# The exponential of a chunked softmax by ScalarE, chunk by chunk from the bank, from couple 5 on

**Trace summary.** How to read it: one execution, slowest core, us unless ns; L and a number is a source line. 1 busy time by engine, 2 the same in 40 slices (tenths; PEclk the granted TensorE clock), 3 DMA queues, 4 the chain that set the end, 5 groups by cost and what they waited for, 6 DMA issues and landing times.

```text
span 1406.9 us, 25104 instructions
## 1 busy us (share of the span) xinstructions
PE 1371.1 (97%) x9888; PEld 1200.3 (85%) x9888; DVE 954.5 (68%) x1310; ACT 627.2 (45%) x1132; POOL 486.8 (35%) x502
## 2 busy tenths in 40 slices
PE   7999999999999899999999999999999999999998
PEld 5778878788788888888887888888999999999998
DVE  7776866865845555553278787777887767777774
ACT  5754432423311245444366565665653333333332
POOL 2123222112111134155273020201148766666652
PEclk9999999999999999999999999999999999999999
DMA  7575755555445689865135433434597344444431
GB/s 273 207 255 189 246 189 189 194 188 195 158 165 172 230 284 411 335 207 187 60 135 190 152 140 115 165 123 150 214 360 271 116 135 135 135 136 135 136 127 54
DMA packets 101733, 262.22 MB, mean 186 GB/s; under 512 B 10224, under 2 KB 17392, under 8 KB 97904
## 3 DMA queue, kind: packets, MB, share of 16 engines
q1 hardware_dynamic: 95712, 207.14, 42.3%
q10 hardware_dynamic: 5904, 53.48, 10.7%
HBM read 160.96 MB, written 99.61 MB: 185 GB/s over the span
## 4 chain that ended last, share of the span: by engine, by line
PE 57%; DVE 4%; DMA 4%; POOL 1%; issue 1%; ACT 1%; DVEq 0%; SPq 0%; ACTq 0%; POOLq 0%
PE bank L835 19%; PE bank L839 19%; PE bank L836 19%; DVE pos L1783 2%; DMA ab_dram<-ga_w 1%; DMA g_raw<-g_dram 1%; DMA g_half<-pos 1%; DVE g_hl L1497 1%; DVE gt L1740 1%; DMA yb<-y_dram 0%; DMA g_dram<-pos 0%; ACT pos L1395 0%; POOL g_sum L811 0%; ACT gt L1396 0%; POOL g_sum L812 0%
## 5 line engine op out<-in xcount | busy, mean ns | idle before, releaser
L835 PE MATMUL bank<-wo,g_hl 128*128 128x256 f32 x1008 | 285.6, 283 | 2.0 <-DVE g_hl L1497 1.0
L836 PE MATMUL bank<-wo,g_hl 128*128 128x256 f32 x1008 | 285.2, 283 | 0.0
L839 PE MATMUL bank<-wo,g_hl 128*128 128x256 f32 x1008 | 285.2, 283 | 0.0
L835 PEld LDWEIGHTS bank<-wo,g_hl 128*128 128x128 f32 x1008 | 193.5, 192 | 2.8 <-issue 1.4
L836 PEld LDWEIGHTS bank<-wo,g_hl 128*128 128x128 f32 x1008 | 193.5, 192 | 0.0
L839 PEld LDWEIGHTS bank<-wo,g_hl 128*128 128x128 f32 x1008 | 193.5, 192 | 0.0
L1497 DVE TENSOR_TENSOR g_hl<-g_raw,g_hl 128x256 fp32r<-128x256 f32 (+1 forms) x144 | 120.0, 873 | 100.1 <-ACT g_hl L1417 100.1
L835 PE MATMUL bank<-yop,wop 128*128 128x512 f32 x448 | 174.8, 390 | 1.0 <-DVE gt L1740 0.8
L1740 DVE TENSOR_TENSOR gt<-bank,gt 128x512 f32<-128x512 f32 (+1 forms) x200 | 122.7, 631 | 76.5 <-PE bank L839 71.9
L839 PE MATMUL bank<-yop,wop 128*128 128x512 f32 x448 | 174.3, 389 | 0.0
L836 PE MATMUL bank<-yop,wop 128*128 128x512 f32 x448 | 174.3, 389 | 0.0
(11 more groups left out here) (164 smaller groups left out, 3036.0 us busy)
## 6 DMA issues: line engine op xcount, KB each, us to landing
g_dram<-pos SPq DMA_DIRECT2D x128, 256.0 KB, 2.5
g_raw<-g_dram SPq DMA_DIRECT2D x64, 512.0 KB, 4.2
wab_ring<-wab_dram ACTq DMA_DIRECT2D x16, 1792.0 KB, 8.8
qk<-qkv SPq DMA_DIRECT2D x36, 512.0 KB, 5.5
ab_raw<-ab_dram SPq DMA_DIRECT2D x72, 256.0 KB, 4.3
wo_dram<-wo_made SPq DMA_DIRECT2D x16, 896.0 KB, 8.2
wo<-wo_dram ACTq DMA_DIRECT2D x16, 896.0 KB, 7.6
yb<-y_dram SPq DMA_DIRECT2D x21, 512.0 KB, 5.4
```

What stands on the lines that cost most here:

```text
L835: nc.tensor.matmul(dst, stat(HI), mov(HI), start=first, stop=False, skip_group_check=onto)
L836: nc.tensor.matmul(dst, stat(LO), mov(HI), start=False, stop=False, skip_group_check=onto)
L839: return nc.tensor.matmul(dst, stat(HI), mov(LO), start=False, stop=last, skip_group_check=onto)
```

**Timings so far.**

| what | value |
|---|---|
| time, median of 3 runs | 1407.91 us (1407.1 to 1413.48) |
| profiled execution, its own time | 1409.01 us |
| profiled execution, span | 1406.9 us |
| TensorE busy | 1371.1 us (97%) |
| VectorE busy | 954.5 us (68%) |
| ScalarE busy | 627.2 us (45%) |
| GpSimd busy | 486.8 us (35%) |
| granted TensorE clock, mean | 0.996 |

**Reference program.**

```
# attention in chunks of 64 tokens: batch 8, heads 8, sequence 576, head size 64
scores = (1 / sqrt(64)) * q_c @ k_c.T             # 64 x 64 for each chunk
scores = scores - max(scores, axis=-1)
attn = exp(scores); attn = attn / (sum(attn, -1) + 1e-9)
x = (attn @ v_c)  laid out as tokens x model      # 4608 x 512
y = ((x @ w1) * (x @ w2)) @ w3 @ w_out            # hidden width 1024, then 512
h = y @ w_in                                      # 2048 wide
out = (max(h, 0) + alpha * min(h, 0)) @ w_out2    # 4608 x 512
```

**Change tried.** For pieces 10 to 35 (couples 5 to 17) VectorE no longer writes the shifted scores into the tile `soft`. It writes the maximum times -1/8 into a small tile of 8 columns, and ScalarE reads the scores from the bank, 64 columns (one chunk) at a time, with that column as bias, and writes the exponential into `soft`. The wait for the transposes of four pieces before moves from VectorE to ScalarE; VectorE waits for the exponential of two pieces before, ahead of writing the small tile. Pieces 0 to 9 are as they were.

```diff
+    BY_CHUNK = 2 * PROLOGUE_COUPLES + 2
...
+        row_neg = [at(f"row_neg{i}", 206.6875 + 0.125 * i, [CH]) for i in range(2)]
...
+            def exp_by_chunk(n):
+
+                i = n % 2
+                act.wait_ge(shifted_ready, n + 1)
+                act.wait_ge(transposed, n - 3)
+                for j in range(CH):
+                    last = nc.scalar.activation(soft[n % 4][:, j, :], bank_s(n, i)[:, D * j:D * j + D], ACT.Exp,
+                                                bias=row_neg[i][:, j:j + 1], scale=SCALE)
+                last.then_inc(exp_ready, 1)
+
             def exp(n):
+                if n >= BY_CHUNK:
+                    exp_by_chunk(n)
+                    return
                 one = soft[n % 4][:, :, :]
                 act.wait_ge(shifted_ready, n + 1)
                 nc.scalar.activation(one, one, ACT.Exp, scale=SCALE).then_inc(exp_ready, 1)
...
                 nc.vector.tensor_reduce(row_max[i][:, :], s3, AX_X, ALU.max).then_inc(max_ready, 1)
                 dve.wait_ge(max_ready, n + 1)
+                if n >= BY_CHUNK:
+
+                    dve.wait_ge(exp_ready, n - 1)
+                    nc.vector.tensor_scalar(row_neg[i][:, :], row_max[i][:, :], -SCALE, None, ALU.mult).then_inc(shifted_ready, 1)
+                    return
                 if n >= 4:
                     dve.wait_ge(transposed, n - 3)
                 nc.vector.tensor_tensor(soft[n % 4][:, :, :], s3, over_keys(row_max[i]), ALU.subtract).then_inc(shifted_ready, 1)
```

**Predicted.** TensorE was taken to set the end, with VectorE's saving counting only at three turns: 1407.9 - 3.1 gives 1404.8, stated as 1405 us, range 1402 to 1409, with 0.89 for within 0.5%.

**Effect.** Run time stayed within half a per cent, down by 0.28%.

The changed kernel takes 1405.68 us (median of 16 runs, 1403.7 to 1408.75), the kernel before, run beside it, 1409.75 us (16 runs, 1406.4 to 1413.48). The ratio is 0.9972, with a 95% interval of 0.9963 to 0.9982: 2.5 to 5.2 us less on 1409.75, 3.9 us in the middle. The profiled execution has a span of 1404.2 us.

The account below looks back on a forecast made before the run.

Parts of the forecast that it names:

- TensorE sets the end here, so only its waits can be won: Middle of the bilinear stage, 125 to 400 us: TensorE's listed waits total about 7.5 us, so a few microseconds at most return.
- VectorE saves 0.52 us for each piece, 1.04 us per couple: Softmax on VectorE: a 691 ns subtraction becomes a multiplication near 171 ns, 26 times, 13.5 us in all.
- That saving counts only at the turns, 3 x 1.0 = 3.1 us: Three turns between token blocks, 1.4 us of wait each: 1.04 us less VectorE work returns about 1 us at each.
- ScalarE's eight short exponentials: ScalarE, each softmax piece: eight take 1.6 to 2.2 us, some 1.3 us more each time, 34 us in all, mostly hidden.
- The way to the other side: Every couple: ScalarE's longer block delays copies and casts, TensorE waits 0.6 us, 13 x 0.6 = 8 us, 1416 us; slower 0.05.
- The sum, 1407.9 - 3.1: Whole kernel: start time 1407.9 us less 3.1 us at the three turns gives 1404.8, stated as 1405 us.

**Why the prediction was right.**

The main cause: at the three turns between blocks of tokens VectorE has no gap of more than 0.1 us and TensorE waits for it. The one couple (two pieces of softmax) that falls into each turn has two subtractions of 691 ns, which become two multiplications of 172 ns, and that takes 1.0 us off VectorE's list. By the starts of the same matmuls in both kernels TensorE gained 1.01, 0.97 and 1.03 us there and nothing between them (0.00 us), 3.0 us in all; the kernel went from 1409.75 to 1405.68 us, ratio 0.9972 (0.9963 to 0.9982).

**TensorE sets the end here, so only its waits can be won.** Right. In 125 to 400 us TensorE's waits on VectorE's last sum of a step fell from 4.3 to 2.1 us, with three of them as before, the longest 1.44 us before and 0.72 after.

**VectorE saves 0.52 us for each piece, 1.04 us per couple.** Right. A multiplication of 8 columns took 172 ns where the subtraction had taken 691. At the middle turn the first operation behind it starts 0.08 us later and not 0.61, and VectorE's list from the first maximum to the last sum was 9.01 us and not 10.01. The 13.5 us that this makes for all 26 pieces cannot be read from the busy time of the whole span, which fell by 11.0 us: up to 400 us it fell by 12.5, and behind that, where both kernels do the same, it was 1.5 us more.

**That saving counts only at the turns, 3 x 1.0 = 3.1 us.** Right in size, 3.0 us, and shown from both sides. With only the three couples of the turns made by chunk the kernel took 1405.36 us, ratio 0.9963 (0.9949 to 0.9978); with only the ten others it took 1409.67 us, ratio 1.0006 (0.9989 to 1.0023). A further 0.94 us taken off VectorE at each turn (row sums over 8 of 64 keys) gave 0.9 us more at each, 1403.87 us in all. So what a turn is worth goes with VectorE's list, about one for one, as long as TensorE still waits; the second step used the wait up. The wait on the last sum alone understates it: it fell by 0.72 us while TensorE gained 1.0. The rest, 0.26 to 0.28 us, lies shortly ahead, at a weight load that had waited for VectorE's low part of an operand; such a wait stands among the weight loads' rows and not the matmuls', and after the change it is gone. The kernel before, weight loads in the timeline of the middle turn:

```profile
269.07 0.19 PEld L835 LDWEIGHTS bank<-xop,wab_even 128*128 128x128 f32 x1 [0.41 <-DVE xop L1497]
```

"Only" was a little too strong. Ahead of the first turn one wait of TensorE for ScalarE's copy, which the prediction had counted among the waits and given no part in the gain, fell from 0.69 to 0.25 us near 137 us. It fell in all three kernels with couples 5 to 7 made by chunk from the bank (0.44 to 0.47 us gained) and in neither of the two without (0.23 and 0.31 us lost). The wait scatters by itself: with only the couples of the turns by chunk, where up to this copy the program is that of before, it was 1.02 us and not 0.69; but it was 0.25 us each time with couples 5 to 7 by chunk. Ahead of the copies, in order of time, GpSimd multiplies the softmax, for which it waits for VectorE's inverse of the row sums, then goes without a pause to its sums of weights, and ScalarE's cast, which stands ahead of the copies in its list, waits for the last of these sums (with only the couples of the turns by chunk GpSimd waited 0.28 us for the load of these weights as well). In the kernel before:

```profile
128.06 1.04 POOL L698 TENSOR_TENSOR soft<-soft,row_inv 128x512 f32<-128x512 f32 x1 [0.56 <-DVE row_inv L1527]
...
133.40 1.05 ACT L1171 CAST wab_even<-wab_sum_late 128x1024 fp32r<-128x1024 f32 x1 [2.64 <-POOL wab_sum_late L707]
```

So VectorE's shorter list can bring this chain forward; with ScalarE's eight instructions alone the wait did not fall, but the chain was not tested by itself.

**ScalarE's eight short exponentials take 1.6 to 2.2 us for a piece, by an estimate of 0.2 to 0.27 us each, and are hidden.** Right. Blocks of eight took 1.74 and 1.82 us, 0.22 to 0.23 us each. ScalarE was busy 28.4 us more over the span, where the prediction had 34: its 1.3 us more for each piece was a little high, 28.4 / 26 is 1.1 us. With the shift left on VectorE and only the exponential cut in eight the kernel took 1409.94 us, ratio 1.0006 (0.9992 to 1.002), though ScalarE's blocks doubled from 0.63 to 1.28 us. At their full length, from the bank with the bias, they cost nothing in the ten couples away from the turns either (1409.67 us). At the middle turn the exponential ended 1.8 us ahead of the row sum that reads it. The Trainium skill (ScalarE: Activation LUTs, "What ACT_TABLE_LOAD costs") gives an exponential with fixed bias and scale 186 ns plus 0.833 ns a column and one with a bias column about 280 ns plus the same, with 93 ns of overlap between neighbours. By an estimate from these figures that is 239 and 333 ns for 64 columns; the records here have 245 and 344, which agrees within 11 ns. With its overlap the same estimate makes a block of eight with the bias near 2.0 us; 1.74 to 1.82 was measured, and the measurement decides.

**The way to the other side, 0.6 us of delay in every couple behind ScalarE's longer blocks.** It did not happen: TensorE's waits for the copies of transposed probabilities were 1.7 us after, 2.1 us before, and TensorE's lead over the kernel before moved by 0.00 us between the turns.

**The sum, 1407.9 - 3.1, given as 1405 us.** The gain is right in size, and that the time itself came within 0.7 us of 1405.68 is in part luck. The start, a median of three runs, was 1.8 us below the 1409.75 of sixteen, and the gain 0.8 us below the 3.9 that was measured; the two errors work against each other, and single runs of the kernel before lie between 1406.4 and 1413.48. Of the 3.9 us in the middle of the interval 3.0 us is at the turns and 0.5 us at the copy near 137 us; 3.5 lies well inside the interval (2.5 to 5.2 us), so nothing more has to be explained. Nor is the clock a rival: it averaged 0.998 over 28 runs of the kernel before and over 16 of the changed one. One candidate for the rest stays open. At the last half block and behind it, where no softmax is left, the profiled executions of the three faster kernels (the changed one, the one with only the couples of the turns by chunk, and the one with the short row sums) gained another 2.23, 2.12 and 1.05 us, and those of the two that were not faster lost 0.40 and 0.74. There TensorE waited for a sum of VectorE that waited for the stores of earlier products to land: 1.48 and 1.07 us in the kernel before, nothing and 0.61 us in the changed one. Whether an earlier arrival shortens these waits or the transfers simply fell so in single executions was not tried; the kernel that had gained most by then gained least here. The first of these waits in the timelines of VectorE and TensorE, kernel before:

```profile
466.63 0.42 DVE L1636 TENSOR_TENSOR ga_w<-bank,ga_v 128x256 f32<-128x256 f32 x1 [4.00 <-DMA ab_dram<-ga_w]
467.11 0.39 PE L835 MATMUL bank<-xop_half,wab_ring 128*128 128x256 f32 x1 [1.48 <-DVE ga_w L1636]
```

**What to carry to other kernels.**

An engine that idles a third of the time can still be the one that holds the bottleneck engine up, in a few places: here some 13 us of work taken from VectorE returned 3.0 us where blocks of tokens hand over and its list has no gaps, and next to nothing elsewhere. So find the stretches in which the bottleneck engine waits for it and price the change there; three of the thirteen changed couples alone gave a ratio of 0.9963, the other ten 1.0006. Moving work on to an engine costs nothing as long as its result is ready before its reader comes, which the timeline shows as a slack (here 3.1 us, of which 1.3 us was used), and as long as what stands behind it in that engine's list is not late either.

**What the runs showed of the hardware.**

Cutting an exponential of 512 columns (0.63 us) into eight of 64 doubled its time from SBUF without a bias column, 1.28 us, and nearly tripled it from the bank with one, 1.74 to 1.82 us. Between the starts of neighbours that is (1.28 - 0.245) / 7 = 0.15 us and (1.74 - 0.344) / 7 = 0.20 us, while their records are 245 and 344 ns long: here the length of one record overstates what a short instruction costs in a row. Which part of the difference the bias column has and which the bank was not separated.
